# A long convolution in three DFT stages: one product of the second stage in split one-pass form, rotation products and their sums joined, the input subtraction moved

## The chip, the cores and the metric

The kernel runs on one core of one Trainium2 chip. The metric is the time of one launch in microseconds (us), the median of several runs. Changes are told apart from noise by comparing runs of both kernels on the same chip.

## The reference

A gated long convolution feeds two mixture-of-experts layers with one chosen expert per token. The change touches the convolution only. Cut down:

```python
B, S, D = 2, 11456, 128
h_filt = (np.maximum(pos_emb @ w1, 0) @ w2) * np.exp(-0.01 * np.arange(S))[:, None]
u = x * v
y = irfft(rfft(u, n=2*S, axis=1) * rfft(h_filt, n=2*S, axis=0), n=2*S, axis=1)[:, :S]
x = (x * y)                       # then _moe_ref, _moe2_ref: argmax expert, relu MLP, gates
```

## The kernel before

The kernel has three parts: a filter stage (0 to about 40 us of the profiled span) that computes the taps, the convolution (about 44 to 765 us), and the two expert layers. All the parts below belong to the convolution.

The sequence of 11456 positions is laid out as 128 x 90 = 11520 and the transform is done in factors of 128 and 90. Channels are handled two at a time, so there are 64 pairs. For one pair there are three signals: the taps (number j = 0) and the two batches of two channels (j = 1, 2). Real and imaginary parts lie side by side. Each pair i goes through these steps:

- GpSimd multiplies x and v (`gate_pair`, L528). ScalarE copies the pair's taps beside them (`stage_taps`, L338) and makes the high part of all six rows of 90 (L344, an fp32r tile `uparts`). VectorE subtracts it from the raw input to get the low part (`split_u`, L443). High and low part together let the first stage use three one-pass fp32r products in the place of an exact fp32 product.
- Stage 1 on TensorE (L371 to L373): 3 j x 2 channels x 3 products of 256 columns.
- Rotation on VectorE (`rotate1`): `twice` multiplies the PSUM result by a cosine table (L436) and by a sine table (L438) into a slot of `tmp`. GpSimd then forms the real and imaginary sums of the crossed halves (`sums`, L519 and L520), here z.
- Stage 2 on TensorE (L383 to L386): four exact fp32 products of 256 columns for each j. The result for j = 0 is the filter's spectrum, which ScalarE copies out (L354, `hs`).
- `times_spectrum` on VectorE and `make_y` on GpSimd multiply the two data signals by it. Stage 3 (L395), `rotate3` and `make_w`, stage 4 (L404, L406), and the product with x (L493) follow.

The order on each engine is written out by hand in `body(i, ...)` of each engine's block. It is software-pipelined over pairs: in one turn TensorE does stage 1 of pair i, stage 2 of pair i - 1, stage 3 of i - 2 and stage 4 of i - 3. The turns run in a hardware loop of two turns each (`skewed`). Engines wait for each other through counting semaphores such as `u_hi`, `u_split`, `rot1`, `z_ready`, `spec_mul`, `y_ready`, `rot3`, `w_ready`. `tmp` has three slots, shared by z0, z1, y0, z2, y1, w0, w1 as the table `SLOT` says, so VectorE waits for GpSimd before it fills a slot again. SP issues the loads of x, v and, again, x (`us`, `vs`, `xe`) in one queue.

In the order listings below, a name's buffer number is left out.

Of the kernel before, what the change touches and what calls it, by code (L numbers as in the profile page):

```python
# [19 lines left out]
P = 128  # L20
# [35 lines left out]
def dft_tables():  # L56
# [81 lines left out]
def build(nc, xc, vc, post, hw1, hw2, gates, w1a, w2a, w1b, w2b, ctab, btab, itab, out, places, bplaces):  # L138
    ctx = ExitStack()
    with ctx:  # L140
# [132 lines left out]
        f1_hi, f1_split = sem("f1_hi"), sem("f1_split")  # L273
        s1_done, s2_done, s3_done, s4_done = sem("s1_done"), sem("s2_done"), sem("s3_done"), sem("s4_done")
# [12 lines left out]
        spare = side[:, N2 * D:]  # L287
        zb = spare[0:N2, 0:2 * 3 * 512].rearrange("p (r j n) -> p r j n", r=2, j=3)
# [21 lines left out]
        with nc.Block() as block:  # L310
            @block.sync
            def _(sp):
                def load_uv(i, r):
                    wait(sp, u_split, i - 1)
                    sp.dma_start(us[:, r, 0:4], xc[:, bass.ds(i, 1)].squeeze(1)).then_inc(x_in[r], 16)
                    wait(sp, gated, i)
                    sp.dma_start(vs[:, :], vc[:, bass.ds(i, 1)].squeeze(1)).then_inc(v_in, 16)
# [17 lines left out]
            def _(act):  # L335
                def stage_taps(i, r):
                    wait(act, u_split, i - 1)
# [5 lines left out]
                    wait(act, s1_done, 3 * i - 3)  # L343
                    nc.scalar.activation(uparts[:, r, 0].rearrange("p s n -> p (s n)"),  # L344
                                         us[:, r].rearrange("p s n -> p (s n)"), ACT.Copy).then_inc(u_hi, 1)
# [12 lines left out]
                stage_taps(0, 0)  # L358
                skewed(act, body)

            @block.tensor
            def _(pe):

                def stage1(i, j, r):
                    b = (3 * r + j) % 2
                    wait(pe, rot1, 3 * i + j - 1)
                    for t in range(2):
                        u = [uparts[:, r, a, (4 if j == 0 else 2 * (j - 1)) + t, :] for a in range(2)]
                        f = [f1_parts[:, a, :].rearrange("p (a k) -> p a k", a=2) for a in range(2)]
                        o = bank[0:N2, b, :].rearrange("p (a t k) -> p a t k", a=2, t=2)[:, :, t, :]  # L370
# [5 lines left out]
                def stage2(k, j, r):  # L376
                    pe.wait_ge(z_ready, 3 * k + j + 1)
                    if j == 0:
                        wait(pe, spectrum, k)
                    else:  # L380
                        wait(pe, spec_mul, 2 * k - 2 + j)
                    o, z = bank[0:N2, 2 + j, :], zb[:, r, j, :]
                    pe.matmul(o[:, 0:256], const("f2_c"), z[:, 0:256], start=True, stop=False)  # L383
                    pe.matmul(o[:, 0:256], const("f2_s"), z[:, 256:512], start=False, stop=True)
                    pe.matmul(o[:, 256:512], const("f2_c"), z[:, 256:512], start=True, stop=False)
                    pe.matmul(o[:, 256:512], const("f2_ns"), z[:, 0:256], start=False,  # L386
                              stop=True).then_inc(s2_done, 1)

                def stage3(k, j, r):
                    pe.wait_ge(y_ready, 2 * k + j + 1)  # L390
                    wait(pe, rot3, 2 * k - 1 + j)
                    for b in range(2):
                        o = bank[:, 5 + j, 0:4 * N2].rearrange("p (a t n) -> p a t n", a=2, t=2)[:, :, b, :]
# [29 lines left out]
                pe.wait_ge(f1_split, 1)  # L423
                skewed(pe, body)
# [5 lines left out]
            def _(dve):  # L430
                def twice(src, cos, sin, rows, width, s, done):
                    a, b = tmp[0:rows, s, 0, 0:width], tmp[0:rows, s, 1, 0:width]
                    n = cos.shape[1]
                    v = src.rearrange("p (a n) -> p a n", n=n)
                    shape = [rows, width // n, n]
                    nc.vector.tensor_tensor(a.rearrange("p (a n) -> p a n", n=n), v,  # L436
                                            cos.unsqueeze(1).broadcast_to(shape), ALU.mult)
                    nc.vector.tensor_tensor(b.rearrange("p (a n) -> p a n", n=n), v,  # L438
                                            sin.unsqueeze(1).broadcast_to(shape), ALU.mult).then_inc(done, 1)

                def split_u(i, r):
                    dve.wait_ge(u_hi, i + 1)
                    nc.vector.tensor_tensor(uparts[:, r, 1].rearrange("p s n -> p (s n)"),  # L443
                                            us[:, r].rearrange("p s n -> p (s n)"),
                                            uparts[:, r, 0].rearrange("p s n -> p (s n)").bitcast(F32),
                                            ALU.subtract).then_inc(u_split, 1)

                def rotate1(i, j, r):
                    dve.wait_ge(s1_done, 3 * i + j + 1)
                    twice(bank[0:N2, (3 * r + j) % 2, :], const("tw_c"), const("tw_s"), N2, 512,  # L450
                          SLOT[f"z{j}"], rot1)

                def times_spectrum(k, j, r):
                    dve.wait_ge(s2_done, 3 * k + j + 2)
                    dve.wait_ge(spectrum, k + 1)
                    twice(bank[0:N2, 3 + j, :], hs[:, 1 - r, 0, j, :], hs[:, 1 - r, 1, j, :], N2, 512,
                          SLOT[f"y{j}"], spec_mul)

                def rotate3(k, j, r):
                    dve.wait_ge(s3_done, 2 * k + j + 1)  # L460
                    twice(bank[:, 5 + j, 0:4 * N2], const("tw3_c"), const("tw3_s"), P, 4 * N2,
                          SLOT[f"w{j}"], rot3)

                def body(i, half, r, known):
                    peeled = isinstance(i, int)

                    if on(i, known, 0):
# [5 lines left out]
                        rotate1(i, 1, r)  # L473
                    if on(i, known, 1):
# [1306 lines left out]
```

## Time and profile before

| | |
|---|---|
| median of 3 runs | 2204.75 us (2202.8 to 2204.94) |
| the profiled execution's own time | 2205.18 us |
| its span | 2203.4 us |
| TensorE busy | 2052.3 us (93%) |
| VectorE busy | 1643.7 us (75%) |
| GpSimd busy | 1307.1 us (59%) |
| ScalarE busy | 966.2 us (44%) |

The shares are means over the whole launch. The engines' shares in the convolution differ from them, so a stage has to be read from its own stretch. A timeline row is a start, a duration, the engine, the line, the operation with output and input, and in brackets the idle time ahead of it with what ended it. Rows of consecutive instructions on one engine overlap by some hundredths of a us, since they are pipelined; the step from one start to the next is what an instruction costs there. PE is TensorE's matmul, PEld its weight load, DVE VectorE, ACT ScalarE, POOL GpSimd, SPq the DMA issue queue of SP.

### The profile page before, as it was taken

What the parts mean: (1) busy time and instruction counts of PE and PEld (TensorE: products, weight loads), DVE (VectorE), ACT (ScalarE), POOL (GpSimd) and SP (SyncE); (2) the same over time, 40 slices, a digit from 0 to 9 for tenths busy, and PEclk for the clock granted to TensorE, in tenths of its full rate; (3) what the DMA queues carried; (4) which work ended last, traced back from release to release, by engine and by line L of the source; (5) the groups of instructions that cost most, each with busy time, mean ns of one, the idle gap of its engine ahead of it and who ended that gap; (6) DMA issues with size and microseconds to landing.
All of it is one profiled execution on the core that took longest, in us unless ns stands there. A gap on an engine that the chain in (4) does not pass through costs nothing.

```text
span 2203.4 us, 37642 instructions
## 1 busy us (share of the span) xinstructions
PE 2052.3 (93%) x11012; PEld 1694.7 (77%) x11012; DVE 1643.7 (75%) x3538; ACT 966.2 (44%) x1655; POOL 1307.1 (59%) x1554
## 2 busy tenths in 40 slices
PE   7999999999999894699999999988399999999996
PEld 5888888888888653488888888887378888888896
DVE  3888888888888659677777777766477777777785
ACT  2111111111111060367676676666256666666674
POOL 1999999999999630446666666544313333333342
PEclk8999999999999995699999999999699999999998
DMA  3111111111111144111111111112701111111110
GB/s 106 45 50 50 50 50 50 50 50 50 50 50 50 48 197 148 33 28 43 43 43 44 43 43 42 37 31 26 212 20 43 47 46 44 47 47 42 35 42 18
DMA packets 96260, 120.85 MB, mean 55 GB/s; under 512 B 14942, under 2 KB 83682, under 8 KB 95362
## 3 DMA queue, kind: packets, MB, share of 16 engines
q1 hardware_dynamic: 75330, 81.72, 12.7%
q0 software_dynamic: 18624, 36.51, 6.0%
q10 hardware_dynamic: 2176, 1.07, 0.2%
q8 instruction: 60, 0.98, 0.2%
q14 instruction: 70, 0.57, 0.1%
HBM read 82.42 MB, written 38.71 MB: 55 GB/s over the span
## 4 chain that ended last, share of the span: by engine, by line
PE 50%; DVE 2%; ACT 2%; issue 2%; SPq 1%; DMA 1%; POOL 1%; DVEq 0%; ACTq 0%; POOLq 0%
PE bank L1204 8%; PE bank L1206 8%; PE bank L1205 8%; PE bank L1539 7%; PE bank L1541 7%; PE bank L1540 7%; PE bank L1242 2%; PE bank L1199 1%; PE bank L1534 1%; SPq L1156 1%; PE bank L1576 1%; DVE w2s L1679 1%; ACT w2s L1604 1%; ACT ht L1615 1%; DMA w_next<-w2b 0%
## 5 line engine op out<-in xcount | busy, mean ns | idle before, releaser
L1522 POOL DMA_INDIRECT out<-orow,xg_b x194 | 194.9, 1005 | 423.9 <-DVE orow L1688 372.4
L1357 DVE SCALAR_TENSOR_TENSOR ht<-bank,ht 128x512 fp32r<-128x512 f32 x388 | 266.8, 688 | 163.7 <-ACT ht L1294 159.6
L1667 DVE SCALAR_TENSOR_TENSOR ht<-bank,ht 128x512 fp32r<-128x512 f32 x388 | 259.5, 687 | 151.4 <-ACT ht L1615 145.4
L1615 ACT ACTIVATE ht<-bank 128x512 fp32r<-128x512 f32 x388 | 229.0, 599 | 217.6 <-PE bank L1541 217.6
L1177 POOL DMA_INDIRECT regions<-srow,place_a x194 | 193.0, 995 | 209.7 <-DVE place_a L1448 164.6
L1294 ACT ACTIVATE ht<-bank 128x512 fp32r<-128x512 f32 x388 | 230.0, 593 | 174.5 <-PE bank L1206 174.2
L344 ACT ACTIVATE uparts<-us 128x540 fp32r<-128x540 f32 x64 | 41.9, 654 | 589.1 <-PE bank L373 482.6
L1167 POOL DMA_INDIRECT xg_a<-token_rows,pick x194 | 209.5, 1080 | 148.9 <-issue 148.9
L436 DVE TENSOR_TENSOR tmp<-bank,consts 90x512 f32<-90x512 f32 (+1 forms) x320 | 197.6, 618 | 50.3 <-POOL yb L520 37.1
L519 POOL TENSOR_TENSOR side<-tmp 90x256 f32<-90x256 f32 (+1 forms) x320 | 213.0, 666 | 17.7 <-DVE tmp L438 13.1
L520 POOL TENSOR_TENSOR side<-tmp 90x256 f32<-90x256 f32 (+1 forms) x320 | 212.8, 665 | 0.0
L438 DVE TENSOR_TENSOR tmp<-bank,consts 90x512 f32<-90x512 f32 (+1 forms) x320 | 196.0, 613 | 0.0
L1204 PE MATMUL bank<-xt,w1s 128*128 128x512 f32 (+1 forms) x448 | 178.6, 399 | 11.5 <-issue 11.2
L1539 PE MATMUL bank<-xt,w1s 128*128 128x512 f32 (+1 forms) x448 | 171.5, 383 | 3.7 <-DVE ht L1667 2.0
L1539 PE MATMUL bank<-ht,w2s 128*128 128x512 f32 (+1 forms) x448 | 164.2, 367 | 7.0 <-DVE w2s L1679 6.3
L395 PE MATMUL bank<-consts,yb 90*128 90x180 f32 x1024 | 167.4, 316 | 1.8 <-DVE tmp L438 1.8
L395 PEld LDWEIGHTS bank<-consts,yb 90*128 90x128 f32 x1024 | 161.6, 190 | 7.6 <-issue 2.3
L1204 PE MATMUL bank<-ht,w2s 128*128 128x512 f32 (+1 forms) x448 | 164.2, 367 | 1.5 <-DVE w2s L1363 1.5
L1206 PE MATMUL bank<-xt,w1s 128*128 128x512 f32 (+1 forms) x448 | 163.9, 366 | 0.0
L1205 PE MATMUL bank<-xt,w1s 128*128 128x512 f32 (+1 forms) x448 | 163.6, 365 | 0.0
L1206 PE MATMUL bank<-ht,w2s 128*128 128x512 f32 (+1 forms) x448 | 163.5, 365 | 0.0
L1541 PE MATMUL bank<-xt,w1s 128*128 128x512 f32 (+1 forms) x448 | 163.2, 364 | 0.0
(235 smaller groups left out, 5410.4 us busy)
## 6 DMA issues: line engine op xcount, KB each, us to landing
us<-xc SPq DMA_DIRECT2D x64, 180.0 KB, 2.4
vs<-vc SPq DMA_DIRECT2D x64, 180.0 KB, 2.3
xe<-xc SPq DMA_DIRECT2D x64, 180.0 KB, 2.3
xg_b<-regions SPq DMA_DIRECT2D x41, 260.0 KB, 2.8
token_rows<-big SPq DMA_DIRECT2D x3, 2580.0 KB, 8.2
w_parts<-w1a SPq DMA_DIRECT2D x8, 512.0 KB, 7.3
w_whole<-w2a SPq DMA_DIRECT2D x8, 512.0 KB, 7.9
w_next<-w1b SPq DMA_DIRECT2D x8, 512.0 KB
```

The lines of the kernel that those rows point to most:

```text
L395: mm = pe.matmul(o, yb[:, r, j, (2 * a + b) * N1:(2 * a + b + 1) * N1], const(g).rearrange("p (a n) -> p a n", a=2), start=(a == 0), stop= ...
L519: nc.gpsimd.tensor_tensor(dst[0], a[:, 0:h], b[:, h:2 * h], re_op)
L520: return nc.gpsimd.tensor_tensor(dst[1], a[:, h:2 * h], b[:, 0:h], im_op)
L1204: pe.matmul(o, w[0], x[0], start=start, stop=False)
L1205: pe.matmul(o, w[0], x[1], start=False, stop=False)
L1206: return pe.matmul(o, w[1], x[0], start=False, stop=stop)
L1294: nc.scalar.activation(ht[:, 0, 512 * g:512 * g + 512], bank[:, g % 4, :], ACT.Relu).then_inc(hid_hi, 1)
L1357: V.scalar_tensor_tensor(ht[:, 1, cols], bank[:, g % 4, :], 0.0, ht[:, 0, cols].bitcast(F32), ALU.max, ALU.subtract).then_inc(hid_lo, 1)
L1539: pe.matmul(o, w[0], x[0], start=start, stop=False)
L1541: return pe.matmul(o, w[1], x[0], start=False, stop=stop)
L1615: nc.scalar.activation(ht[:, 0, 512 * g:512 * g + 512], bank[:, g % 4, :], ACT.Relu).then_inc(hid_hi, 1)
L1667: V.scalar_tensor_tensor(ht[:, 1, cols], bank[:, g % 4, :], 0.0, ht[:, 0, cols].bitcast(F32), ALU.max, ALU.subtract).then_inc(hid_lo, 1)
```

## The change

1. Stage 2 of the taps (j = 0) is done in split one-pass products, as stage 1 is. ScalarE makes a high part of z0 (`zhigh`), VectorE subtracts it (`split_z`, result `zlow`), the 90 x 270 table is split once at the start (`f2_parts`), and TensorE does three products of 512 columns and six of 256 in the place of four exact ones of 256. The data signals (j = 1, 2) stay exact.
2. `twice` is one VectorE instruction of twice the length in the place of two. Its table holds cosine and signed sine side by side, its PSUM input is read twice by a step of zero.
3. GpSimd's z and w sums are one instruction each (`crossed`), whose second operand is read with its halves in the reverse order. For that the outputs of stages 1 and 3 are written in another order (the channel outermost). The y sums remain two instructions.
4. `split_u` moves from behind the rotation of z2 to behind the rotation of z1. Its result `ulow` takes the place of the raw input in memory, so the next load of x and the next taps copy wait for stage 1 (`s1_done`) in the place of `u_split`.

```diff
@@ tables
-        "tw_c": np.cos(t1), "tw_s": np.sin(t1),
-        "f2_c": np.cos(f2), "f2_s": np.sin(f2), "f2_ns": -np.sin(f2),
+        "tw": np.concatenate([np.cos(t1), np.cos(t1), -np.sin(t1), np.sin(t1)], 1),
+        "f2": np.concatenate([np.cos(f2), np.sin(f2), -np.sin(f2)], 1),
-        "tw3_c": np.cos(t1).T, "tw3_s": np.sin(t1).T,
+        "tw3": np.concatenate([np.cos(t1).T, np.cos(t1).T, np.sin(t1).T, -np.sin(t1).T], 1),
@@ memory
+        ulow = Space(nc, conv.at).take("ulow", [P, 2, 6, N2], F32R)
         us = sb("us", [P, 2, 6, N2], stack=conv)
-        uparts = sb("uparts", [P, 2, 2, 6, N2], F32R, stack=conv)
+        uhigh = sb("uhigh", [P, 2, 6, N2], F32R, stack=conv)
+        f2_parts = sb("f2_parts", [N2, 2, 3 * N2], F32R, stack=conv)
+        zhigh = sb("zhigh", [N2, 512], F32R, stack=conv)
@@ sync, load_uv
-                    wait(sp, u_split, i - 1)
+                    wait(sp, s1_done, 3 * i - 3)
@@ scalar, stage_taps and body
-                    wait(act, u_split, i - 1)
+                    wait(act, s1_done, 3 * i - 3)
...
+                    if on(i, known, 0):
+                        act.wait_ge(z_ready, 3 * i + 1)
+                        wait(act, s2_done, 3 * i - 2)
+                        nc.scalar.activation(zhigh[:, :], zb[:, r, 0, :], ACT.Copy).then_inc(z_hi, 1)
@@ tensor, stage1 and stage2
-                        o = bank[0:N2, b, :].rearrange("p (a t k) -> p a t k", a=2, t=2)[:, :, t, :]
+                        o = bank[0:N2, b, 256 * t:256 * t + 256].rearrange("p (a k) -> p a k", a=2)
...
-                    pe.matmul(o[:, 0:256], const("f2_c"), z[:, 0:256], start=True, stop=False)
-                    pe.matmul(o[:, 0:256], const("f2_s"), z[:, 256:512], start=False, stop=True)
-                    pe.matmul(o[:, 256:512], const("f2_c"), z[:, 256:512], start=True, stop=False)
-                    pe.matmul(o[:, 256:512], const("f2_ns"), z[:, 0:256], start=False,
-                              stop=True).then_inc(s2_done, 1)
+                    if j == 0:
+                        f = [f2_parts[:, a, :].rearrange("p (c k) -> p c k", c=3) for a in range(2)]
+                        z = [zhigh[:, :], zlow[:, r, 0, :]]
+                        pe.matmul(o, f[0][:, 0], z[0], start=True, stop=False)
+                        pe.matmul(o, f[0][:, 0], z[1], start=False, stop=False)
+                        pe.matmul(o, f[1][:, 0], z[0], start=False, stop=False)
+                        for c, dst, src in ((1, re, im), (2, im, re)):
+                            pe.matmul(o[:, dst], f[0][:, c], z[0][:, src], start=False, stop=False)
+                            pe.matmul(o[:, dst], f[0][:, c], z[1][:, src], start=False, stop=False)
+                            mm = pe.matmul(o[:, dst], f[1][:, c], z[0][:, src], start=False, stop=c == 2)
+                    else:
...
@@ vector
-                    nc.vector.tensor_tensor(a.rearrange("p (a n) -> p a n", n=n), v,
-                                            cos.unsqueeze(1).broadcast_to(shape), ALU.mult)
-                    nc.vector.tensor_tensor(b.rearrange("p (a n) -> p a n", n=n), v,
-                                            sin.unsqueeze(1).broadcast_to(shape), ALU.mult).then_inc(done, 1)
+                    n = table.shape[2]
+                    shape = [rows, 2, runs, n]
+                    nc.vector.tensor_tensor(
+                        tmp[0:rows, s, :, 0:runs * n].rearrange("p k (a n) -> p k a n", n=n),
+                        src.rearrange("p (a n) -> p a n", n=n).unsqueeze(1).broadcast_to(shape),
+                        table.unsqueeze(2).broadcast_to(shape), ALU.mult).then_inc(done, 1)
+                def split_z(i, r):
+                    dve.wait_ge(z_hi, i + 1)
+                    nc.vector.tensor_tensor(zlow[:, r, 0, :], zb[:, r, 0, :], zhigh[:, :].bitcast(F32), ALU.subtract).then_inc(z_split, 1)
@@ gpsimd
-                    nc.gpsimd.tensor_tensor(dst[0], a[:, 0:h], b[:, h:2 * h], re_op)
-                    return nc.gpsimd.tensor_tensor(dst[1], a[:, h:2 * h], b[:, 0:h], im_op)
+                    a, b = (tmp[0:rows, s, k, 0:4 * n].rearrange("p (t a n) -> p a t n", t=2, a=2) for k in range(2))
+                    return nc.gpsimd.tensor_tensor(dst, a, b[:, ::-1, :, :], ALU.add)
```

On VectorE, one turn of the loop before has these rows from the rotation of z0 on; in the output, `tmp<-bank,consts` is a rotation and `tmp<-bank,hs` a spectrum product, and brackets name the semaphore that a row waits for.

```order
L436 TENSOR_TENSOR tmp<-bank,consts 90x512 [waits s1_done]
L438 TENSOR_TENSOR tmp<-bank,consts 90x512
L449 REGISTER_ALU [waits w_ready]
L436 TENSOR_TENSOR tmp<-bank,consts 90x512 [waits s1_done]
L438 TENSOR_TENSOR tmp<-bank,consts 90x512
L436 TENSOR_TENSOR tmp<-bank,hs 90x512 [waits spectrum,s2_done,w_ready]
L438 TENSOR_TENSOR tmp<-bank,hs 90x512
L449 REGISTER_ALU [waits z_ready]
L436 TENSOR_TENSOR tmp<-bank,consts 90x512 [waits s1_done]
L438 TENSOR_TENSOR tmp<-bank,consts 90x512
L442 REGISTER_ALU
L443 TENSOR_TENSOR uparts<-us,uparts 128x540 [waits u_hi]
```

The same place of the changed kernel, where `ulow` is the input's low part and `zlow` the taps' one:

```order
L483 REGISTER_ALU [waits z_ready]
L463 TENSOR_TENSOR tmp<-bank,consts 90x1024 [waits s1_done]
L483 REGISTER_ALU [waits w_ready]
L463 TENSOR_TENSOR tmp<-bank,consts 90x1024 [waits s1_done]
L472 REGISTER_ALU
L474 TENSOR_TENSOR ulow<-us,uhigh 128x540 [waits u_hi]
L463 TENSOR_TENSOR tmp<-bank,hs 90x1024 [waits spectrum,s2_done,w_ready]
L483 REGISTER_ALU [waits z_ready]
L463 TENSOR_TENSOR tmp<-bank,consts 90x1024 [waits s1_done]
L480 TENSOR_TENSOR zlow<-side,zhigh 90x512 [waits z_hi]
L463 TENSOR_TENSOR tmp<-bank,hs 90x1024 [waits spectrum,s2_done,z_ready]
```

Each pair of products has become one row, the input's subtraction stands ahead of the first spectrum product, and where it stood there is the subtraction of z0.

On GpSimd, one turn before from the gate product on, where `side<-tmp` is a z sum (90x256) or a w sum (128x180) and `yb<-tmp` a y sum:

```order
L528 TENSOR_TENSOR us<-us,vs 128x360
L532 ISA
L135 ISA
L519 TENSOR_TENSOR side<-tmp 90x256
L520 TENSOR_TENSOR side<-tmp 90x256
L532 REGISTER_ALU
L135 REGISTER_ALU
L519 TENSOR_TENSOR side<-tmp 90x256
L520 TENSOR_TENSOR side<-tmp 90x256
L539 ISA
L519 TENSOR_TENSOR yb<-tmp 90x256
L520 TENSOR_TENSOR yb<-tmp 90x256
```

And of the changed kernel:

```order
L559 TENSOR_TENSOR us<-us,vs 128x360
L563 ISA
L135 ISA
L554 TENSOR_TENSOR side<-tmp 90x512
L563 REGISTER_ALU
L135 REGISTER_ALU
L554 TENSOR_TENSOR side<-tmp 90x512
L569 ISA
L573 TENSOR_TENSOR yb<-tmp 90x256
L574 TENSOR_TENSOR yb<-tmp 90x256
```

The z sums are one row each, and the y sums still two. The w sums further on go from 128x180 twice to one 128x2x180.

## Rows read from the trace of the kernel before

**Rows 1.** Busy time by stretch: us, PE, PEld, DVE, ACT, POOL (x count), PEclk, DMA share, GB/s

```profile
66.00:741.00 675.00, 675.00 (x3810) 556.22 (x3809) 575.00 (x1044) 94.26 (x183) 662.01 (x921) 1.00 0.18 49
```

**Rows 2.** Timeline, GpSimd: the first half of a y0 sum, 36 pairs apart

```profile
124.74 0.97 POOL L519 TENSOR_TENSOR yb<-tmp 90x256 f32<-90x256 f32 x1 [0.20 <-DVE tmp L438]
...
520.85 0.97 POOL L519 TENSOR_TENSOR yb<-tmp 90x256 f32<-90x256 f32 x1 [0.20 <-DVE tmp L438]
```

**Rows 3.** Waits from 100 to 700 us: total us, times, longest us

```profile
DVE tmp L436 <- ACT hs L354: 51.4, 55, 1.0
...
PEld bank L371 <- DVE tmp L438: 11.1, 48, 0.3
POOL yb L519 <- DVE tmp L438: 5.5, 28, 0.2
```

**Rows 4.** Timeline, TensorE: stages 1 and 2 of one turn, and the next turn

```profile
402.30 0.28 PE L372 MATMUL bank<-f_parts,uparts 128*90 128x256 f32 x1
...
402.88 0.60 PE L383 MATMUL bank<-side,consts 90*90 90x256 f32 x2
...
404.73 0.28 PE L372 MATMUL bank<-f_parts,uparts 128*90 128x256 f32 x1
...
413.28 0.28 PE L372 MATMUL bank<-f_parts,uparts 128*90 128x256 f32 x1
```

**Rows 5.** Timeline, TensorE in the expert part: one-pass products of 512 columns

```profile
1099.99 0.39 PE L1205 MATMUL bank<-ht,w2s 128*128 128x512 f32 x1
...
1100.21 0.39 PE L1206 MATMUL bank<-ht,w2s 128*128 128x512 f32 x1
```

**Rows 6.** Timeline, GpSimd: first w sum, gate product, z0, y0, z2

```profile
404.70 0.57 POOL L519 TENSOR_TENSOR side<-tmp 128x180 f32<-128x180 f32 x1
...
406.88 0.96 POOL L528 TENSOR_TENSOR us<-us,vs 128x360 f32<-128x360 f32 x1
407.79 0.73 POOL L519 TENSOR_TENSOR side<-tmp 90x256 f32<-90x256 f32 x1
...
410.78 0.96 POOL L519 TENSOR_TENSOR yb<-tmp 90x256 f32<-90x256 f32 x1 [0.20 <-DVE tmp L438]
...
412.90 0.73 POOL L519 TENSOR_TENSOR side<-tmp 90x256 f32<-90x256 f32 x1
```

**Rows 7.** Timeline, GpSimd: y0 to z2 sums, last pair with a subtraction, then without

```profile
729.79 1.11 POOL L519 TENSOR_TENSOR yb<-tmp 90x256 f32<-90x256 f32 x1
...
732.09 0.73 POOL L519 TENSOR_TENSOR side<-tmp 90x256 f32<-90x256 f32 x1
...
739.91 0.72 POOL L519 TENSOR_TENSOR yb<-tmp 90x256 f32<-90x256 f32 x1
...
741.28 0.73 POOL L519 TENSOR_TENSOR side<-tmp 90x256 f32<-90x256 f32 x1
```

**Rows 8.** Timeline, head of the stage: a subtraction that starts behind a GpSimd sum

```profile
61.37 0.72 POOL L520 TENSOR_TENSOR yb<-tmp 90x256 f32<-90x256 f32 x1
61.59 1.07 DVE L443 TENSOR_TENSOR uparts<-us,uparts 128x540 fp32r<-128x540 f32 x1
62.05 1.21 POOL L519 TENSOR_TENSOR side<-tmp 90x256 f32<-90x256 f32 x1
```

**Rows 9.** Timeline, VectorE and ScalarE of one turn

```profile
403.25 0.51 DVE L436 TENSOR_TENSOR tmp<-bank,consts 128x360 f32<-128x360 f32 x1
...
407.04 0.69 DVE L436 TENSOR_TENSOR tmp<-bank,consts 90x512 f32<-90x512 f32 x1
...
407.65 0.68 DVE L438 TENSOR_TENSOR tmp<-bank,consts 90x512 f32<-90x512 f32 x1
...
408.01 0.66 ACT L344 ACTIVATE uparts<-us 128x540 fp32r<-128x540 f32 x1 [9.43 <-PE bank L373]
...
409.25 0.69 DVE L436 TENSOR_TENSOR tmp<-bank,hs 90x512 f32<-90x512 f32 x1 [0.92 <-ACT hs L354]
```

**Rows 10.** DMA issues of the filter stage: KB, median us to landing

```profile
consts<-ctab SPq DMA_DIRECT2D x1, 1130.0 KB, 7.3
```

More of the change, by code:

```diff
@@ L423, in _ @@
                 pe.wait_ge(f1_split, 1)
+                pe.wait_ge(f2_split, 1)
                 skewed(pe, body)
@@ L430, in _, with twice @@
             def _(dve):
[L431 to L435, printed above, removed]
-                    nc.vector.tensor_tensor(a.rearrange("p (a n) -> p a n", n=n), v,
-                                            cos.unsqueeze(1).broadcast_to(shape), ALU.mult)
-                    nc.vector.tensor_tensor(b.rearrange("p (a n) -> p a n", n=n), v,
-                                            sin.unsqueeze(1).broadcast_to(shape), ALU.mult).then_inc(done, 1)
+                def twice(src, table, runs, rows, s, done):
+                    n = table.shape[2]
[4 more added lines that the diff above has]
+                        table.unsqueeze(2).broadcast_to(shape), ALU.mult).then_inc(done, 1)
@@ L473, in body @@
                         rotate1(i, 1, r)
+                    if on(i, known, 0) and not (peeled and i == PAIRS - 1):
+                        split_u(i + 1, 1 - r)
                     if on(i, known, 1):
@@ L479, in body @@
                         rotate1(i, 2, r)
-                    if on(i, known, 0) and not (peeled and i == PAIRS - 1):
-                        split_u(i + 1, 1 - r)
+                    if on(i, known, 0):
+                        split_z(i, r)
                     if on(i, known, 1):
@@ L514, in _, with crossed @@
             def _(pool):
[L515 to L523 removed]
+                def crossed(s, rows, n, dst):
+                    a, b = (tmp[0:rows, s, k, 0:4 * n].rearrange("p (t a n) -> p a t n", t=2, a=2) for k in range(2))
+                    return nc.gpsimd.tensor_tensor(dst, a, b[:, ::-1, :, :], ALU.add)
                 def gate_pair(i, half, r):
@@ L533, in make_z @@
                     wait(pool, s2_done, 3 * (i - 2) + j + 1)
-                    z = zb[:, r, j, :]
-                    sums(parts(N2, SLOT[f"z{j}"]), (z[:, 0:256], z[:, 256:512]), 256,
-                         False).then_inc(z_ready, 1)
+                    crossed(SLOT[f"z{j}"], N2, N1,
+                            zb[:, r, j, :].rearrange("p (a t n) -> p a t n", a=2, t=2)).then_inc(z_ready, 1)
                 def make_y(k, j, r):
@@ L540, in make_y @@
                     wait(pool, s3_done, 2 * (k - 2) + j + 1)
+                    a, b = (tmp[0:N2, SLOT[f"y{j}"], k] for k in range(2))
                     y = yb[:, 1 - r, j, :]
-                    sums(parts(N2, SLOT[f"y{j}"]), (y[:, 0:256], y[:, 256:512]), 256,
-                         True).then_inc(y_ready, 1)
+                    nc.gpsimd.tensor_tensor(y[:, 0:256], a[:, 0:256], b[:, 256:512], ALU.subtract)
+                    nc.gpsimd.tensor_tensor(y[:, 256:512], a[:, 256:512], b[:, 0:256], ALU.add).then_inc(y_ready, 1)
                 def make_w(k, j, r):
@@ L547, in make_w @@
                     wait(pool, s4_done, k - 1)
-                    w = [wb[:, r, a, 2 * j:2 * j + 2, :].rearrange("p s n -> p (s n)") for a in range(2)]
-                    sums(parts(P, SLOT[f"w{j}"]), w, 2 * N2, True).then_inc(w_ready, 1)
+                    crossed(SLOT[f"w{j}"], P, N2, wb[:, r, :, 2 * j:2 * j + 2, :]).then_inc(w_ready, 1)
                 def body(i, half, r, known):
```

49 lines of the change are left out of this document (30 added, 19 removed).

## The prediction

> **What bounds the kernel now.** I read the busy times by stretch first. The change lies in the convolution, and its steady part is one stretch of 675 us in which TensorE shows 675.00 us busy at a granted clock of 1.00 (2.4 GHz), GpSimd 662, VectorE 575 and ScalarE 94 [rows 1]. The reader should see two engines without slack there, not one. The first y0 sum of a pair starts at 124.74, and that of the pair 36 further on 396.11 us later, so a pair takes 11.00 us [rows 2], and the stretch holds 61 of the 64 pairs.
>
> The waits say which of the two engines leads [rows 3]. TensorE waits only for VectorE's rotation, 48 times and 11.1 us in all, 0.2 us each time, which costs its pipelined products less than 0.1 us. GpSimd waits 28 times and 5.5 us in some 54 pairs, 0.1 us a pair. VectorE waits 0.9 us a pair for the spectrum copy, which stands on ScalarE behind the copy of the gated input, which in turn waits for GpSimd. So there is a ring GpSimd, ScalarE, VectorE, GpSimd that hardly ever waits for TensorE. GpSimd works 11.00 - 0.10 = 10.90 us a pair, and TensorE's own products need about 10.95 (402.30 to 413.28 is 10.98, with such a wait in it [rows 4]). Neither can fall much alone: a gain needs both.
>
> **TensorE's part.** Five steps of one-pass products of 256 columns take 402.30 to 402.88, 0.116 us each. The four exact products of the second stage take from 402.88 to 404.73 less one such step, 1.73 us [rows 4]. The new taps part has three one-pass products of 512 columns and six of 256. Products of 512 columns in the expert part follow each other after 0.22 us [rows 5]. So 3 x 0.22 + 6 x 0.116 = 1.36 us, and 0.37 us a pair is saved. The nine weight loads hide as the first stage's loads do. The outputs written in one run instead of two take the same columns; I give them nothing. TensorE's floor becomes 10.95 - 0.37 = 10.6 us.
>
> **GpSimd's part: the joined sums.** The gate product of 360 elements takes a step of 0.91 us (406.88 to 407.79) and two undisturbed sums of 256 take 1.37 us (739.91 to 741.28), 0.685 each, so an element costs (0.91 - 0.685) / 104 = 2.16 ns [rows 6, 7]. One sum of 512 is then 0.91 + 152 x 2.16 ns = 1.24 us, 0.13 less than two halves. The four w sums take 2.18 us (404.70 to 406.88). Joined they are two of 360 elements, 1.82 us like two gate products, 0.36 less. Three z and two w sums save 0.39 + 0.36 = 0.75 us a pair. The y sums stay apart. No row shows a GpSimd operand that is read in crossed halves with a backward step. It could cost nothing more (the lower bound) or eat the whole saving (two halves, the nearest row above); I take the lower, since its inner runs are still 90 to 128 elements long.
>
> **The subtractions against GpSimd.** This is the term that decides. The y0 pair of sums takes 1.37 us where VectorE has no subtraction beside it (739.91 to 741.28), and 2.30 us (729.79 to 732.09) or 2.12 us (410.78 to 412.90) where the input subtraction runs then [rows 6, 7]. That subtraction (L443) reads two operands from SBUF, and costs GpSimd 0.93 or 0.75 us, 0.84 on average, which is more than the 0.62 us that I take for its own step (its 540 elements beside 512 in 0.61 [rows 9]). In the head of the stage GpSimd's sum began first (61.37), the subtraction at 61.59 took 1.07 us instead of 0.70, and the next sum 1.21 instead of 0.73: VectorE lost 0.37, GpSimd 0.48 [rows 8]. The change adds one more subtraction of that kind per pair, 512 elements for the taps' z, and moves the input's one. All rotations and the spectrum products read PSUM on one side and show no such effect.
>
> The Trainium skill has this in "SBUF — State Buffer", section "Who interferes with whom": a VectorE instruction with two SBUF inputs contends with a GpSimd instruction that reads SBUF, and whichever issues first holds the shared interface to its end. The trace agrees in both directions (0.84 us lost by the one, 0.37 by the other). By the rule alone, with 0.6 us for each of two holds, GpSimd would work 10.90 - 0.75 - 0.84 + 1.2 = 10.5 us; by the rows it is more.
>
> The z subtraction stands behind the rotation of z2, where the input's stood, against the y0 and z2 sums: 0.84 us. The input's subtraction now stands behind the rotation of z1. It is ready when ScalarE's copy (408.01, 0.66 us) ends, at 408.7; VectorE is free at 408.3 and today waits until 409.25 there anyway [rows 9]. At 408.7 a joined z0 sum would be running (407.79 to 409.03), so the order is that of rows 8: VectorE waits 0.35 us, GpSimd loses 0.5 to 0.6; I take 0.62, the subtraction's step. GpSimd's work: 10.90 - 0.75 - 0.84 + 0.84 + 0.62 = 10.77 us. With the wait it has today, 0.1 us, that is about **10.85 us** a pair. Bounds: 0.48 for each subtraction gives 10.27, under TensorE's floor, which then decides (10.6); 0.93 for each gives 11.17 and with waits 11.27.
>
> **VectorE and ScalarE.** Joined products save one fixed part each. A product of 360 elements lasts 0.51 us (403.25) and one of 512 lasts 0.68 (407.65), and steps 0.61 (407.04 to 407.65) [rows 9]. So an element costs 1.1 ns and the fixed part of a step is about 0.05; one of 1024 steps 0.61 + 512 x 1.1 ns = 1.17 us. Seven joins save 7 x 0.05 = 0.35 us, and the z subtraction adds 0.6. VectorE, 575 of 675 us busy, works 9.4 us a pair today and 9.7 then and has room, but its waits are in the ring: moving the input subtraction puts 409.03 + 0.62 = 409.65 in the place of 409.25 as the start of the y0 products, 0.4 us later, and the products behind it follow. What covers this is that GpSimd too is later there, ending z1 at about 410.9, when y0's products (1.17 us from 409.65) are ready. If GpSimd were faster, that 0.4 would show. ScalarE gets one more copy of about 0.57 us and is at 14%. It is queued behind the spectrum copy and ahead of the next taps copy, which nobody waits for before the gate.
>
> **Loads.** The x load of a pair now waits until the first stage of two pairs before is done, since the low part lies where the raw input lay. That is 4 us later than now, and the v and xe loads are queued behind it. They land in about 2.3 us, and the gate that needs them comes 7 us later: nothing. The constants grow by 436 columns, 218 KB on 1130 KB that land in 7.3 us, 1.4 us at the same rate [rows 10]; VectorE's first product waits for PE and constants alike, so up to 1 us, and the split of the second table adds under 0.5 us ahead of the first pair. At the tail the joined products give back about as much. I take +0.7 us.
>
> **Sum.** (11.00 - 10.85) x 61 = 9.2 us less, 0.7 more: 8.5 us off. The profiled execution took 2205.18 us with a span of 2203.4, and the median is 2204.75, so I take the change from the median: **2196 us**. The measurement tells a change from none from about 0.2%, 4.4 us, which is 0.07 us a pair.
>
> **The rivals.**
> First, TensorE is the bound again and the whole saving comes out. That needs GpSimd under 10.6: subtractions that cost 0.5 to 0.6 each, as in the head. For it speaks that joined sums make it likelier that GpSimd is first. Period 10.6 to 10.75: 15 to 24 us less, 2181 to 2190. Chance 0.17.
> Second, nothing measurable: the second subtraction at 0.84 to 0.9 and the later y0 products take what the joins give. The steady rows (0.75 and 0.93) speak for it. Period 10.92 to 11.06, 2200 to 2209. Chance 0.22.
> Third, slower, by port contention alone: both subtractions at 0.93 plus VectorE's wait behind a joined sum, which can now be up to 1.24 us instead of 0.69. With both at 0.93 the period is 11.17 to 11.27, 11 to 17 us more, 2216 to 2222; the case begins where the last one ends. It decides from about 0.9 us of GpSimd time per subtraction. Chance 0.17.
> Fourth, the crossed sums cost as much as two halves: 10.85 + 0.75 = 11.6 us, 0.6 x 61 + 0.7 = 37 us more than now, 2242; with half the saving lost it would be 2219. The straight rows say nothing against it, only that runs stay long. Chance 0.08.
> My forecast, 10.75 to 10.92 (2190 to 2200), has 0.36.
>
> So faster 0.53, same 0.22, slower 0.25. The range runs from 2183 (TensorE's floor with small waits) to 2215 (the third case to its middle).
>
> **What the profile will show.** TensorE's second stage for the taps at 1.36 us. A z sum of 512 at 1.24 us step and a w sum at 0.91; more means the fourth rival. Sums beside either subtraction longer by 0.6 to 0.9 us, or subtractions of over 0.9 us where VectorE waits. GpSimd still nearly all busy, and TensorE with a few tenths of a us of waits a pair for VectorE. I would be wrong if GpSimd had clear idle time and TensorE none, if the subtractions cost GpSimd well under 0.6, or if VectorE's chain of waits, not its work, set the period. Outside the convolution nothing should move by more than 1 us.

## The result, and the profile after

The changed kernel takes **2174.74 us** (median of 4 runs, 2174.21 to 2175.78), the kernel before 2204.85 us beside it (2202.8 to 2208.27): a ratio of 0.9864, 95% interval 0.9849 to 0.9879. It is faster by 30 us. I had forecast 2196 and a range from 2183; the direction came out, the size did not, and the range did not hold it.

Where the 30.6 us between the two profiled spans (2203.4 and 2172.8) went, read from landmarks of both timelines: the filter stage ended 0.4 us earlier, the convolution took 24.0 us less, and the part behind it, which the change does not touch, 6.1 us less. In the convolution the period of a pair fell from 11.00 to 10.64 us (the gate products of GpSimd at 106.58 and 691.54 lie 55 pairs apart), which is 0.37 x 61 = 22.6 us; the rest is head and tail.

The busy time of the steady stretch of the changed kernel (columns as in [rows 1]), and its waits from 100 to 700 us, without one of 0.2 us:

```profile
66.00:720.00 654.00, 653.84 (x3871) 554.53 (x3870) 616.63 (x675) 133.19 (x244) 617.03 (x616) 1.00 0.17 51
```

```profile
ACT uhigh L349 <- POOL us L559: 466.1, 56, 8.4
POOL side L554 <- DVE tmp L463: 19.9, 56, 0.5
DVE ulow L474 <- ACT uhigh L349: 18.6, 56, 0.3
DVE big L526 <- PE bank L433: 14.6, 55, 0.3
POOL yb L573 <- DVE tmp L463: 9.6, 58, 0.2
```

Against [rows 1, 3] the reader should see that TensorE no longer waits for VectorE at all, that VectorE now waits for TensorE's last stage in every pair (L526 on L433, 55 times, where there were 5 such waits before), and that GpSimd has 37 us of 654 idle. The two-sided bound of before looks like a TensorE bound now, which the run with TensorE relieved tests below. VectorE is at 94% and GpSimd at 94%.

TensorE's timeline of the taps' second stage (L401 to L407, then the next stage's L382) shows the new price:

```profile
401.30 0.40 PE L401 MATMUL bank<-zhigh,f_parts 90*90 90x512 f32 x1
...
401.54 0.39 PE L402 MATMUL bank<-zlow,f_parts 90*90 90x512 f32 x1
...
402.00 0.28 PE L405 MATMUL bank<-zhigh,f_parts 90*90 90x256 f32 x1
...
402.72 0.28 PE L382 MATMUL bank<-f_parts,uhigh 128*90 128x256 f32 x1
```

1.42 us where there were 1.73 [rows 4] and I had worked out 1.36.

GpSimd and VectorE in one turn, the answer to [rows 6, 9]; a row with x2 holds two instructions:

```profile
402.62 1.68 POOL L554 TENSOR_TENSOR side<-tmp 128x360 f32<-128x360 f32 x2 [0.25 <-DVE tmp L463]
404.25 0.95 POOL L559 TENSOR_TENSOR us<-us,vs 128x360 f32<-128x360 f32 x1
405.17 3.00 POOL L554 TENSOR_TENSOR side<-tmp 90x512 f32<-90x512 f32 x2
405.98 1.04 DVE L474 TENSOR_TENSOR ulow<-us,uhigh 128x540 fp32r<-128x540 f32 x1 [0.34 <-ACT uhigh L349]
406.95 1.21 DVE L463 TENSOR_TENSOR tmp<-bank,hs 90x1024 f32<-90x1024 f32 x1
408.08 1.21 DVE L463 TENSOR_TENSOR tmp<-bank,consts 90x1024 f32<-90x1024 f32 x1
408.24 0.72 POOL L573 TENSOR_TENSOR yb<-tmp 90x256 f32<-90x256 f32 x1
...
409.21 0.98 DVE L480 TENSOR_TENSOR zlow<-side,zhigh 90x512 fp32r<-90x512 f32 x1
409.61 1.72 POOL L554 TENSOR_TENSOR side<-tmp 90x512 f32<-90x512 f32 x1
```

And the groups from 100 to 700 us (count, busy, mean ns, idle ahead):

```profile
L554 POOL TENSOR_TENSOR side<-tmp 90x512 f32<-90x512 f32 x169 | 265.9, 1587 | 0.0
L554 POOL TENSOR_TENSOR side<-tmp 128x360 f32<-128x360 f32 x112 | 91.8, 824 | 20.3 <-DVE tmp L463 19.9
L574 POOL TENSOR_TENSOR yb<-tmp 90x256 f32<-90x256 f32 x114 | 83.2, 730 | 0.0
L480 DVE TENSOR_TENSOR zlow<-side,zhigh 90x512 fp32r<-90x512 f32 x57 | 58.6, 1029 | 0.0
L474 DVE TENSOR_TENSOR ulow<-us,uhigh 128x540 fp32r<-128x540 f32 x56 | 58.4, 1043 | 18.6 <-ACT uhigh L349 18.6
```

The input subtraction takes 1.04 us where it took 0.70, the new one 1.03, so VectorE pays about 0.35 us for each. The first begins during a joined z0 sum, the second (409.21) during the second half of the y0 sum (408.93). What GpSimd loses shows in the sum behind, z1 and z2: the z0 and z1 sums together take 3.00 us, where two of 1.27 would take 2.5. A z sum that meets neither lasts 1.27 us (below, from the run with TensorE relieved); the mean is 1.587, so the three z sums of a pair lose 3 x 0.32 = 0.95 us to the two subtractions, **0.48 us each** and not 0.84. The y sums, at 0.73, are not touched. A w sum lasts 0.82 us, less than the gate product of as many elements (0.95), which I had used as its price.

Theory after these rows: TensorE paces the changed kernel at 10.64 us, and the split pays because GpSimd got cheap enough: by the joins, and because each subtraction now falls on a sum that began first, so that VectorE shares the price. The rivals: the joins alone carry the gain; the split alone would do; the place of the subtraction does not matter; the ring of waits and not TensorE sets the pace.

### The profile page after: what moved, and what is told of

It is laid out like the page before. It is cut to its first block, busy times and chain, and to the rows that moved or that the text cites. A ratio compares the mean times of both kernels' runs of the same rounds, so it can differ in the third digit from the quotient of the medians.

```text
span 2172.8 us, 37224 instructions
## 1 busy us (share of the span) xinstructions
PE 2025.8 (93%) x11076; PEld 1687.0 (78%) x11076; DVE 1686.5 (78%) x3155; ACT 1008.3 (46%) x1720; POOL 1260.4 (58%) x1234
## 4 chain that ended last, share of the span: by engine, by line
PE 51%; DVE 2%; issue 2%; ACT 2%; SPq 1%; DMA 1%; POOL 1%; DVEq 0%; ACTq 0%; POOLq 0%
PE bank L1234 8%; PE bank L1236 8%; PE bank L1235 8%; PE bank L1569 7%; PE bank L1571 7%; PE bank L1570 7%; PE bank L1272 2%; PE bank L1229 1%; PE bank L1564 1%; SPq L1186 1%; PE bank L1606 1%; DVE w2s L1709 1%; ACT w2s L1634 1%; ACT ht L1645 1%; DMA w_next<-w2b 0%
## 5 line engine op out<-in xcount | busy, mean ns | idle before, releaser
L554 POOL TENSOR_TENSOR side<-tmp 90x512 f32<-90x512 f32 (+1 forms) x320 | 406.8, 1281 | 34.2 <-DVE tmp L463 33.7
L463 DVE TENSOR_TENSOR tmp<-bank,consts 90x1024 f32<-90x1024 f32 (+1 forms) x320 | 332.6, 1083 | 7.6 <-PE bank L384 3.5
L349 ACT ACTIVATE uhigh<-us 128x540 fp32r<-128x540 f32 x64 | 42.1, 658 | 513.2 <-POOL us L559 513.2
L1234 PE MATMUL bank<-xt,w1s 128*128 128x512 f32 (+1 forms) x448 | 177.8, 397 | 12.2 <-issue 12.2
L1569 PE MATMUL bank<-xt,w1s 128*128 128x512 f32 (+1 forms) x448 | 171.0, 382 | 3.9 <-DVE ht L1697 2.3
L1569 PE MATMUL bank<-ht,w2s 128*128 128x512 f32 (+1 forms) x448 | 163.9, 366 | 7.5 <-DVE w2s L1709 6.8
L1234 PE MATMUL bank<-ht,w2s 128*128 128x512 f32 (+1 forms) x448 | 162.7, 363 | 1.5 <-DVE w2s L1393 1.5
L1236 PE MATMUL bank<-xt,w1s 128*128 128x512 f32 (+1 forms) x448 | 163.4, 365 | 0.0
L1235 PE MATMUL bank<-xt,w1s 128*128 128x512 f32 (+1 forms) x448 | 162.9, 364 | 0.0
L1571 PE MATMUL bank<-xt,w1s 128*128 128x512 f32 (+1 forms) x448 | 162.7, 363 | 0.0
L1570 PE MATMUL bank<-xt,w1s 128*128 128x512 f32 (+1 forms) x448 | 162.3, 362 | 0.0
L1571 PE MATMUL bank<-ht,w2s 128*128 128x512 f32 (+1 forms) x448 | 162.2, 362 | 0.0
L1236 PE MATMUL bank<-ht,w2s 128*128 128x512 f32 (+1 forms) x448 | 162.0, 362 | 0.0
```

Source lines behind the costliest of these rows:

```text
L463: nc.vector.tensor_tensor(tmp[0:rows, s, :, 0:runs * n].rearrange("p k (a n) -> p k a n", n=n), src.rearrange("p (a n) -> p a n", n=n).uns ...
L554: return nc.gpsimd.tensor_tensor(dst, a, b[:, ::-1, :, :], ALU.add)
L1234: pe.matmul(o, w[0], x[0], start=start, stop=False)
L1235: pe.matmul(o, w[0], x[1], start=False, stop=False)
L1236: return pe.matmul(o, w[1], x[0], start=False, stop=stop)
L1569: pe.matmul(o, w[0], x[0], start=start, stop=False)
```

## The experiments

All ratios are against the kernel before, run on the same chip. The periods are read from the gate products of the profiled runs, over 50 pairs and more. What undoes a part of the change keeps the rest of it, the new output order of stages 1 and 3 too.

**Joins without the split.** The second stage in four exact products for all signals, `split_z` and the copy ahead of it gone:

```diff
-                    if j == 0:
-                        ... nine one-pass products ...
-                    else:
+                    if True:
                         f = const("f2").rearrange("p (c k) -> p c k", c=3)
```

> The changed kernel with the second stage of the taps back in four exact products, without the copy and the subtraction that split z0; the joined products and sums, the moved input subtraction and the new output orders stay. Theory (TensorE sets the changed kernel's pace, and its gain is the 0.37 us a pair that the second stage gives): TensorE is back at 10.95 us a pair, only 0.05 under the 11.00 of before, so 2198 to 2203 us in all, with GpSimd idle over 0.8 us a pair. Rival (the joins and the outputs in one run carry the gain, the split stage little): under 2185 us.

Measured: 2194.35 us, 0.996 (0.9945 to 0.9974), period 10.97. The period is what the theory asked for, TensorE shows no wait, and VectorE waits 1.6 us a pair for TensorE. The time is below both of my bounds for the theory, because the expert part was 5.5 us shorter here too (1432.0 us), and the convolution ended 5 us earlier, of which the period explains only 2. The joins alone carry little of the gain.

**Split without the joins.** Products and sums each in two instructions again, as in the next two experiments together.

> The changed kernel with the VectorE products and the GpSimd z and w sums each back in two instructions; the split second stage and the moved subtraction stay. Theory (the split pays only if the joins make room): GpSimd's work is 10.9 us of before, less 0.84 for the one subtraction, plus twice 0.45 to 0.84 for two, so 10.96 to 11.7 us a pair; I expect 11.1 to 11.4, 2205 to 2224 us with the 5 us that the expert part gave added or not, slower than before or equal. Rival (the joins are not needed, a subtraction costs GpSimd little wherever it stands): under 2185 us.

Measured: 2201.97 us, 0.999 (0.9981 to 1.0), period 11.03, TensorE waiting for VectorE in every pair (0.6 us of idle weight loads). So the split without the joins is worth nothing in time, though the moved subtraction and the new output order are there, which rules out that the joins are not needed; but it did not go over 11.1 as I expected, since each subtraction cost GpSimd about 0.47 us here too (z sums of L556 at 1.04 mean against 0.73).

**GpSimd's sums apart**, all else as in the changed kernel:

```diff
-                    return nc.gpsimd.tensor_tensor(dst, a, b[:, ::-1, :, :], ALU.add)
+                    nc.gpsimd.tensor_tensor(dst[:, 0], a[:, 0], b[:, 1], ALU.add)
+                    return nc.gpsimd.tensor_tensor(dst[:, 1], a[:, 1], b[:, 0], ALU.add)
```

> The changed kernel with only GpSimd's z and w sums back in two instructions each. Theory: GpSimd works 9.85 us a pair in the changed kernel, and 0.75 to 1.0 more here, so 10.7 to 10.9 with its waits 10.8 to 11.1 a pair: it leads again, 2187 to 2204 us, and TensorE shows waits for VectorE. Rival (GpSimd has room for it, 0.6 us idle a pair, and the joins on VectorE alone make the room): 2174 to 2180 us.

Measured: 2190.29 us, 0.994 (0.9923 to 0.9956), period 10.87. GpSimd leads again: it is busy 492 of the 500 us from 100 to 600, and TensorE waits 24 us for VectorE from 100 to 700. As the theory has it, the joined sums are worth 0.24 us a pair over two instructions each in the new order. Against the kernel before they save more of GpSimd's work, since a half w sum lasts 0.50 us here and lasted 0.57 there [rows 6].

**VectorE's products apart**, all else as in the changed kernel:

```diff
-                    nc.vector.tensor_tensor(tmp[0:rows, s, :, 0:runs * n]..., src..., table..., ALU.mult).then_inc(done, 1)
+                    for k in range(2):
+                        ins = nc.vector.tensor_tensor(tmp[0:rows, s, k, 0:runs * n]..., src..., table[:, k, :]..., ALU.mult)
+                    ins.then_inc(done, 1)
```

> The changed kernel with only VectorE's rotation and spectrum products back in two instructions each. Theory (TensorE's 10.6 us sets the pace and the ring stands at 10.51, so there is 0.1 us of room, and seven joins are worth 0.05 us each on VectorE, which is in the ring): 0.2 to 0.35 us a pair longer, 2182 to 2196 us, with TensorE waiting for VectorE. Rival (VectorE's joins are worth nothing, its waits for ScalarE take them up): 2174 to 2178 us.

Measured: 2185.97 us, 0.9919 (0.9902 to 0.9936), period 10.72. The median is in the range that I gave, the period is not: the joined products are worth 0.08 us a pair and not 0.2 to 0.35. Between the two profiled spans lie 11.9 us: the first gate product comes 1.4 us later, the convolution takes 8.1 us more (2.5 of them behind its last gate product), and the expert part 2.4.

**The input subtraction back** behind the rotation of z2, in the changed kernel:

```diff
-                    if on(i, known, 0) and not (peeled and i == PAIRS - 1):
-                        split_u(i + 1, 1 - r)
                     if on(i, known, 1):
...
                         rotate1(i, 2, r)
+                    if on(i, known, 0) and not (peeled and i == PAIRS - 1):
+                        split_u(i + 1, 1 - r)
```

> The changed kernel with the input subtraction back behind the rotation of z2, so that both subtractions follow each other there. Theory (a subtraction is cheap for GpSimd, 0.45 us and not 0.84, because it meets a longer sum that began first, wherever it stands): within 0.1 us a pair of the changed kernel, 2174 to 2182 us. Rival (the new place is what makes it cheap, since VectorE idled there): 0.3 us a pair and more lost, over 2190 us.

Measured: **2241.6 us**, 1.0169 (1.0152 to 1.0187), 67 us slower than the changed kernel. The theory's half of this expectation was wrong by far: a subtraction is not cheap wherever it stands. The periods are of two kinds, 11.0 us (23 of the last 59) and 12.0 to 12.1. Two turns of one timeline show why, a short one (from 387.64) and a long one (from 398.65):

```profile
387.64 0.71 DVE L474 TENSOR_TENSOR ulow<-us,uhigh 128x540 fp32r<-128x540 f32 x1
387.64 1.29 POOL L574 TENSOR_TENSOR yb<-tmp 90x256 f32<-90x256 f32 x1
388.26 1.21 DVE L480 TENSOR_TENSOR zlow<-side,zhigh 90x512 fp32r<-90x512 f32 x1
...
398.65 0.72 POOL L574 TENSOR_TENSOR yb<-tmp 90x256 f32<-90x256 f32 x1
398.69 1.26 DVE L474 TENSOR_TENSOR ulow<-us,uhigh 128x540 fp32r<-128x540 f32 x1
399.34 1.75 POOL L554 TENSOR_TENSOR side<-tmp 90x512 f32<-90x512 f32 x1
399.87 1.76 DVE L480 TENSOR_TENSOR zlow<-side,zhigh 90x512 fp32r<-90x512 f32 x1
401.56 1.21 DVE L463 TENSOR_TENSOR tmp<-bank,hs 90x1024 f32<-90x1024 f32 x1
...
402.85 0.75 POOL L573 TENSOR_TENSOR yb<-tmp 90x256 f32<-90x256 f32 x1 [1.76 <-DVE tmp L463]
```

Where the subtraction is there together with the sum, it runs in 0.71 us and the sum takes 1.29. Where the sum began 0.04 us earlier, the subtraction waits (1.26), the joined z2 sum gets in behind it, and the second subtraction waits for that whole sum (1.76). The two wait in turns, the y1 products come a us later, and GpSimd then idles 1.76 us. So it is in every turn of the steady part: where the first subtraction takes 0.71 us a short period goes with it, and where it takes 1.26 to 1.29, behind a sum that began up to 0.04 us earlier, a long one. Every second turn is a long one, and the turns between are mostly short; what about the loop of two turns makes them differ was not tried. This is the mechanism of the prediction's third rival, but in another order of instructions.

**The same move back without the split**, the edit just shown in the kernel with the joins alone, so with one subtraction only:

> The changed kernel with the second stage in exact products (no z0 split) and with the input subtraction back behind the rotation of z2: one subtraction, joined sums, the old place. It tells whether the 67 us that the changed kernel lost with its subtraction put back come from the place or from two subtractions in a row. Theory (two in a row each meet a sum that began first, the second one a joined sum of 1.24 us, and what stands behind them is late; one alone costs the 0.84 us of before and has GpSimd's room): period 10.96 to 11.05 us, 2193 to 2202 us. Rival (the old place alone is fatal as soon as the sums are joined): 11.3 us and more, 2214 us and above.

Measured: 2196.47 us, 0.9962 (0.9949 to 0.9975), period 10.97, as with the joins alone. So the old place costs nothing that shows beside TensorE's 10.97 us with one subtraction. The moved-back kernel's mean period was 11.62, and the part of it above 10.97 at least comes from two in a row.

**Only the move**, in the kernel before:

```diff
+                    if on(i, known, 0) and not (peeled and i == PAIRS - 1):
+                        split_u(i + 1, 1 - r)
                     if on(i, known, 1):
...
                         rotate1(i, 2, r)
-                    if on(i, known, 0) and not (peeled and i == PAIRS - 1):
-                        split_u(i + 1, 1 - r)
```

> The kernel before with only one edit: the input subtraction stands behind the rotation of z1, where it does in the changed kernel. Theory (VectorE idled 0.9 us there, and GpSimd loses only 0.45 us instead of 0.84 when its sum began first): GpSimd gets 0.3 to 0.4 us a pair free, TensorE's 10.95 us sets the pace, 0.05 less than 11.00: 2200 to 2203 us, with GpSimd idle 0.3 us a pair or more. Rival (the y0 products come 0.4 us later in the ring, as my prediction had it): the period grows to 11.2 or more, 2215 us and above.

Measured: 2200.51 us, 0.9983 (0.997 to 0.9995), period 10.97. Its VectorE subtraction and the GpSimd half sum that meets it, in one turn:

```profile
404.13 1.11 DVE L443 TENSOR_TENSOR uparts<-us,uparts 128x540 fp32r<-128x540 f32 x1 [0.36 <-ACT uparts L344]
...
404.62 1.20 POOL L519 TENSOR_TENSOR side<-tmp 90x256 f32<-90x256 f32 x1
```

The half sum at 403.94 had begun first, VectorE waits 0.4 us, GpSimd loses 0.47 instead of 0.84 and idles 0.4 us a pair. The same edit as in the changed kernel, and the same sharing of the price, with halves as sums. The rival, that the later y0 products lengthen the ring, falls: VectorE waits 0.65 us a pair for TensorE instead.

**A short subtraction**, in the kernel before; 90 of 540 elements from the fourth pair on, so most of the low part is missing:

```diff
+                    part = slice(0, 6) if isinstance(i, int) and i < 3 else slice(0, 1)
+                    nc.vector.tensor_tensor(uparts[:, r, 1, part], us[:, r, part],
+                                            uparts[:, r, 0, part].bitcast(F32),
```

> The kernel before with the input subtraction cut to one sixth (90 of 540 elements) from the fourth pair on, so the low part of the input is left out for most rows. It measures what the subtraction costs GpSimd and what TensorE needs by itself. Theory: the y0 pair of GpSimd sums falls from 2.1 to 2.3 us to 1.4 to 1.6, GpSimd idles 0.7 us a pair, and the period is TensorE's own, 10.95: 2200 to 2203 us. Rival (the ring of waits and not TensorE's products sets the 11.00): under 10.8, 2192 us or less.

Measured: 2202.89 us, 0.9994 (0.9985 to 1.0003), period 10.97, all four sums of y at 0.73 us. This shows that the 0.84 us of before came from the subtraction alone, and that 10.97 is TensorE's own time: TensorE shows no wait, and VectorE waits 0.6 us a pair for it. The kernel before was within 0.04 us of TensorE's floor.

**TensorE relieved**: the taps' second stage of the changed kernel cut to its first two products, so the result is not the transform; all waits stay:

```diff
-                        ... nine one-pass products ...
+                        pe.matmul(o, f[0][:, 0], z[0], start=True, stop=False)
+                        mm = pe.matmul(o, f[0][:, 0], z[1], start=False, stop=True)
```

> The changed kernel with the taps' second stage cut to two products of 512 columns out of nine products, so its result is not the transform; all waits, copies and subtractions stay. TensorE has 0.9 us a pair less to do, 9.7 us. Theory (the changed kernel is paced by TensorE at 10.6 us with the ring of GpSimd, ScalarE and VectorE close behind at 10.2 to 10.5): 2160 to 2170 us, VectorE or GpSimd without idle time. Rival (the ring is the bound already): 2173 to 2176 us. Second rival (much room is left): under 2150 us.

Measured: 2171.77 us, 0.9855 (0.9838 to 0.9873), period **10.51**. TensorE is idle 35 of 649 us and waits for VectorE in every pair. Its row for the stretch, and one z sum that met no subtraction:

```profile
66.00:715.00 649.00, 613.84 (x3456) 499.61 (x3455) 618.57 (x679) 133.68 (x244) 617.96 (x618) 1.00 0.18 52
```

```profile
411.74 1.27 POOL L549 TENSOR_TENSOR side<-tmp 90x512 f32<-90x512 f32 x1
```

The ring of waits stands 0.13 us under TensorE's 10.64, so TensorE does pace the changed kernel, and little more is to be had there: 7 us even with most of a stage gone. It is the waits and not an engine's work that set 10.51: by their idle gaps GpSimd and VectorE each work 10.03 us a pair. The period is at the upper end of what I expected, and the time of 2171.77 us is above my 2160 to 2170: the median fell by 3 us only, as its expert part took 1435.1 us in the profile against 1431.4.

**The part behind the convolution.** Two paddings of the table of constants in the kernel before, 436 and 20 unused columns:

```diff
     t["iota_e"] = np.tile(E - np.arange(E), (P, 1))
+    t["filler"] = np.zeros((P, 436))
```

> The kernel before with 436 unused columns of zeros at the end of its table of constants, so that the constants are as large as in the changed kernel, the load is 218 KB longer, and every tensor behind them lies 1744 bytes further on. All five kernels seen so far with the larger table need 1431 to 1432.5 us from the end of the convolution to the end of the launch, the kernel before 1437.5. Theory (the 5 to 6 us there come with the place of the tensors): 2198.5 to 2200 us, the convolution as before. Rival (they come from what the convolution leaves behind or from chance in the weight loads between the layers): 2204 to 2206 us.

> The kernel before with 20 unused columns of zeros at the end of its table of constants: the tensors behind it lie 80 bytes further on, the load is 10 KB longer. With 436 columns the part behind the convolution took 1432.8 us in the profile instead of 1437.5. Theory (it is where the tensors lie, not the longer load, that does it, and a small shift can do it too): 1432 to 1434 us there, 2199 to 2201.5 us in all. Rival (it needs the large shift, or it is the longer load): 1436 to 1438 us there, 2203 to 2206.

Measured: 2202.01 us, 0.999 (0.9981 to 0.9998), with 1432.8 us behind the convolution, and 2205.72 us, 1.0003 (0.9994 to 1.0012), with 1436.8. The first seemed to support the theory that the place of the tensors does it, though its 2202.01 us is neither in the theory's range nor in the rival's. But with the large table the split without the joins took 1434.7 (my expectation above counts it wrongly among those up to 1432.5), the changed kernel with the products apart 1433.8, and the one with TensorE relieved 1435.1. What goes with it better is the clock. From 640 to 790 us behind the convolution's end, in the thin last groups of the first layer, the rows of before and after are:

```profile
1405.88:1555.88 150.00, 128.38 (x921) 120.10 (x920) 100.14 (x330) 95.96 (x172) 66.15 (x65) 0.97 0.15 29
```

```profile
1381.43:1531.43 150.00, 126.81 (x946) 118.49 (x944) 102.48 (x345) 95.59 (x173) 68.82 (x67) 1.00 0.16 33
```

After the change TensorE has its full clock (1.00, 2.4 GHz) there, before it a mean of 0.97: some 10 of the 150 us, in three pieces, ran at 1.2 GHz. TensorE had been busy 7.92 of the 10.30 us ahead of the first of them (1443.00 to 1453.30). More is done in the same 150 us after the change (946 products against 921). From its first to its last product the first layer took 646.1 to 646.7 us in the five profiles with 0.97, 643.1 to 643.2 in the three with 1.00, and 644.0 to 645.6 in the others. That is 3 of the 6 us; 1.6 lie in the loading of the second layer's weights (22.2 us from first to last issue against 23.8), and 1.5 behind it.

This is one profile of each kernel, and the clock also differs between executions of one and the same program. The ten of the moved subtraction have a mean granted clock over the launch from 0.960 in the longest (2206.2 us) to 0.966 in the shortest (2195.85 us). So what the profiles show between kernels can be in part what one kernel shows between launches. Why the clock falls in one launch and not in another is open, and so is whether the table's size has a part in it.

## Why the prediction was wrong

**What held.** That TensorE and GpSimd were both bounds, and that a gain needs both: each half alone moved the period by 0.04 us at most (10.97 and 11.03), both together by 0.37. TensorE's floor of 10.6 came out at 10.64; its stage took 1.42 us, not 1.36. A joined VectorE product stepped 1.13 us (406.95 to 408.08) for 1.17. The crossed sums cost nothing extra, so the fourth rival fell. The loads stayed hidden, and the y0 products came 2.70 us behind the gate instead of 2.37, close to the 0.4 I gave.

**The step that failed** is "the z subtraction ... against the y0 and z2 sums: 0.84 us", and with it "GpSimd's work: ... = 10.77 us". GpSimd worked 10.03 us a pair, its period less the idle gaps of its rows. The terms of the difference of 0.74: the two subtractions cost 0.95 in place of 1.46, so 0.51, and two w sums stepped 0.81 and not 0.91 us, so 0.2. The 10.90 that I started from was itself about 0.1 high: the idle gaps of before add up to 0.20 us a pair, and [rows 3] lists only a part of them. The three add to some 0.07 more than the difference, which I can't assign. I carried the price of the steady state of before, where the subtraction got in ahead of a sum, to a place where a sum began first. [rows 8] had the other price, 0.48, and I used it for neither but took 0.62 for one. The order at the place of the z subtraction came out as: rotation of z2 done at 409.21, the second half of the y0 sum begun at 408.93.

With 0.48 for both, my own bound stood there: GpSimd at 10.27, "under TensorE's floor, which then decides (10.6)". So the first rival, to which I gave 0.17, is what happened: 10.64 in place of my 10.85, which is 13 of the 21 us between forecast and result.

**The second miss** is "outside the convolution nothing should move by more than 1 us". It moved by 6.1, and this carried the time below even the first rival's 2181. The unchanged code was put at nothing, and ran 6.1 us shorter in these two profiles; whether the change has a part in it is open. A range must hold such a size, where the later part is twice as long as the changed one (1431.4 us against 700). The runs of the kernel before alone reach from 2200 to 2209 us.

**What I got right for a wrong place.** The third rival's mechanism, a VectorE subtraction stuck behind a joined sum of 1.24 us, is real and can be dear. It costs the input subtraction 0.35 us in the changed kernel, where VectorE had room, and the second subtraction 1.1 us where the two stand in a row. The Trainium skill's rule ("SBUF — State Buffer", "Who interferes with whom", that issue order decides who blocks) is what the two turns of the moved-back kernel show, 0.71 and 1.29 us against 0.72 and 1.26; the estimate that I made from it, 10.5 us of GpSimd work, was nearer to the 10.03 than my own sum of 10.77.

## What to carry to other kernels

Where VectorE reads two SBUF operands while GpSimd works, the price belongs to the pair, about 0.8 us here for a 0.6 us subtraction (0.84 and nothing, or 0.48 and 0.35): ask for each meeting who begins first, and who of the two has room. Two such instructions in a row against long GpSimd instructions cost 67 us here; in the changed kernel instructions that read PSUM stand between them. Where two engines are within 1% of each other as bounds, single edits measure as nothing, and only the combination shows what each is worth.

## What the runs showed of the hardware that I had not expected

- GpSimd's w sums of 128x180 took 0.50 us each when the program gave them as two runs of 90 (the sums apart and the split without joins, L554 and L556), and 0.565 as one run of 180 [rows 6]. Joined, 360 elements take 0.82 us, and the in-place gate product of 360 elements 0.95. What makes the difference was not tried.
- Two subtractions that wait in turns with GpSimd's sums gave one program two periods, 11.0 and 12.0 to 12.1 us, in one execution; the starts that go with the one and the other differ by 0.04 us at most.
- The mean granted clock of the same 150 us of unchanged work was 0.97 in some profiles and 1.00 in others, worth 3 us, and that of a whole launch went from 0.960 to 0.966 between executions of one program, with 10 us between them.
